# Hash bits of masked attention heads: column-half projection, one VectorE instruction, and placement by small transfers

**Trace summary.** One profiled execution on the slowest core, in us unless ns is written; L12 is line 12 of the kernel. 1 busy time (PEld: TensorE's weight loads), 2 busy tenths in 40 slices (PEclk: granted clock), 3 DMA queues, 4 the chain that ended last, 5 costly groups with the idle time before them and its releaser, 6 DMA issues. The chain is left out here.

```text
span 726.7 us, 11879 instructions
## 1 busy us (share of the span) xinstructions
PE 690.4 (95%) x3796; PEld 541.9 (75%) x3796; DVE 385.0 (53%) x828; ACT 391.9 (54%) x797; POOL 298.1 (41%) x260
## 2 busy tenths in 40 slices
PE   5899999999999998999999999999999989999986
PEld 4667666766776756888888888888888978888864
DVE  4888888888888856111112111211112757886571
ACT  3777776677777655323333333333333656676663
POOL 6655655655565201544534454445443012332110
PEclk9999999999999999999999999999999999999999
DMA  4112211111220493200000000000000000000102
GB/s 155 45 55 78 85 55 54 54 54 55 90 71 11 93 336 103 58 0 0 0 0 0 0 0 0 0 0 0 0 0 10 21 0 2 0 1 30 59 2 87
DMA packets 25196, 30.28 MB, mean 42 GB/s; under 512 B 8784, under 2 KB 19152, under 8 KB 25168
## 3 DMA queue, kind: packets, MB, share of 16 engines
q1 hardware_dynamic: 25168, 29.93, 12.9%
HBM read 26.78 MB, written 3.15 MB: 41 GB/s over the span
## 5 line engine op out<-in xcount | busy, mean ns | idle before, releaser
L885 DVE SCALAR_TENSOR_TENSOR hid_l<-psT,hid_h 128x512 fp32r<-128x512 f32 x48 | 33.2, 691 | 212.1 <-ACT hid_h L861 212.1
L909 POOL TENSOR_TENSOR w_l<-w_raw,w_h 128x512 fp32r<-128x512 f32 x48 | 61.9, 1290 | 134.7 <-ACT w_h L852 134.7
L409 ACT ACTIVATE probs<-psS,scale_bias 128x768 f32<-128x768 f32 x96 | 95.1, 991 | 36.9 <-DVE scale_bias L490 36.4
L480 DVE TENSOR_REDUCE negmax<-psS 128x1 f32<-128x768 f32 x96 | 91.5, 953 | 9.5 <-PE psS L317 5.1
L330 PE MATMUL psT<-ident,probs 128*128 128x128 f32 x576 | 84.1, 277 | 3.8 <-ACT pt L418 1.8
L330 PEld LDWEIGHTS psT<-ident,probs 128*128 128x128 f32 x576 | 66.4, 141 | 21.3 <-issue 9.6
L852 ACT ACTIVATE w_h<-w_raw 128x512 fp32r (+1 forms) x48 | 30.3, 631 | 95.2 <-PE psS L818 95.2
L316 PE MATMUL psS<-k_hh,q_lh 128*128 128x384 f32 x192 | 73.8, 385 | 4.2 <-ACT probs L409 2.0
L807 PE MATMUL psT<-x_h,w_h 128*128 x192 | 74.8, 390 | 0.7 <-DVEq L877 0.7
L807 PE MATMUL psT<-x_h,w_l 128*128 x192 | 74.8, 390 | 0.0
L807 PE MATMUL psT<-x_l,w_h 128*128 x192 | 74.8, 389 | 0.0
(11 more groups left out here) (184 smaller groups left out, 1453.3 us busy)
## 6 DMA issues: line engine op xcount, KB each, us to landing
raw<-qk SPq DMA_DIRECT2D x16, 768.0 KB, 4.7
w_raw<-w SPq DMA_DIRECT2D x16, 256.0 KB, 6.8
w_raw<-w SPq DMA_DIRECT2D x4, 1024.0 KB, 8.8
raw_v<-v_n SPq DMA_DIRECT2D x16, 192.0 KB, 2.3
out<-y_out SPq DMA_DIRECT2D x12, 256.0 KB, 2.0
wvg_raw<-wv SPq DMA_DIRECT2D x4, 128.0 KB, 3.1
wqk_raw<-wq SPq DMA_DIRECT2D x4, 128.0 KB, 2.8
wqk_raw<-wk SPq DMA_DIRECT2D x4, 128.0 KB, 2.7
```

Of the source, the lines that this page charges most:

```text
L409: nc.scalar.activation(probs[j % 3][:].rearrange("p (c n) -> p c n", c=2), psS[:, score_slot(p, j), :, 0:HALF], ACT.Exp, bias=scale_bias[: ...
L480: nc.vector.tensor_reduce(negmax[:, p, j:j + 1], psS[:, score_slot(p, j), :, 0:HALF], AXIS.XY, ALU.max, negate=True).then_inc(rowmax_ready, 1)
L909: nc.gpsimd.tensor_tensor(w2_l[s][:].rearrange("p a b -> p (a b)"), w2_raw[:, f, :], w2_h[s][:].rearrange("p a b -> p (a b)").bitcast(F32) ...
```

**Old kernel.**

| what | value |
|---|---|
| time, median of 3 runs | 727.9 us (727.56 to 729.34) |
| the profiled execution: its own time, span | 728.61 us, 726.7 us |
| busy share of the span: PE, PEld, DVE, ACT, POOL | 95%, 75%, 53%, 54%, 41% |
| granted TensorE clock, mean over the span | 0.995 of full speed (2.4 GHz) |
| row maxima `negmax` that start in 30 to 220 us | 72, that is 12 heads in 190 us |
| one DVE copy `pt<-psT` of 128x384 from PSUM | 0.55 us |
| DMA engines from the start | busy without a gap from 1 to about 10 us |
| `pj` (64 KB) from issue to landing | 1.8 us |
| size of one `raw<-qk` and one `raw_v<-v_n` load | 768 KB, 192 KB |

**Task.**

```python
q_bits = (np.einsum('bhsd,dk->bhsk', q, proj) > 0)      # proj is 64 x 6
k_bits = (np.einsum('bhsd,dk->bhsk', k, proj) > 0)
mask = q_bucket[:, :, :, None] == k_bucket[:, :, None, :]   # buckets: the 6 bits as a number
scores = scale * np.matmul(q, k.transpose(0, 1, 3, 2))
scores = np.where(mask, scores, -1000000000.0)
scores = scores - np.max(scores, axis=-1, keepdims=True)
attn = np.exp(scores)
attn = attn / (np.sum(attn, axis=-1, keepdims=True) + 1e-09)
return np.matmul(attn, v).astype(np.float32)
```

**Patch.** The projection becomes 64 columns wide (bits and negated bits of q in its first 12 columns, of k in columns 32 to 43; the negations are made once on VectorE). The hash of the first 384 rows of a head goes to PSUM partitions 0 to 63, that of the last 384 to partitions 64 to 127. One VectorE instruction over 128x384 turns both into bits, already scaled for the keys; it replaces two over 64x768 and the GpSimd multiplication. Four SBUF-to-SBUF transfers a head (12 partitions x 384 each) on the sync engine's queue carry the bits to rows 64 to 75 of `q_hb` and `k_lb`; the rows below are zeroed once at the start. The first head's q and k are loaded by two transfers, and ScalarE copies q ahead of k there.

```diff
SCALE = 1.0 / D ** 0.5
...
 R = 32
...
-def build_constants(nc, ctx, con, start_loads):
+def build_constants(nc, ctx, con, start_loads, mask_rows):
...
     rounded = ctx.enter_context(nc.semaphore("identity_rounded"))
...
     with nc.Block() as block:
...
         def _(sp):
...
                                     fill=-BIG, base=0, pattern=[[-1, P]], channel_multiplier=1).then_inc(made, 1)
+            pool.wait_ge(made, 4)
+            nc.gpsimd.memset(mask_rows[0], 0.0).then_inc(zeroed, 1)
+            pool.wait_ge(zeroed, 1)
...
         def _(dve):
+            for rows in mask_rows[1:]:
+                last = nc.vector.memset(rows, 0.0)
+            last.then_inc(cast, 1)
             dve.wait_ge(made, 4)
...
             nc.vector.memset(con["one"][:], 1.0).then_inc(cast, 1)
...
             nc.vector.tensor_copy(con["rep"][:].rearrange("p (n r) -> p n r", r=R),
                                   con["fold"][:].unsqueeze(1).to_broadcast([P, 4, R])).then_inc(cast, 1)
...
         def _(act):
...
         q8 = sb("q8", [D, S])
-        bits = sb("bits", [P, S], BF16)
         probs = [sb(f"probs{n}", [P, S]) for n in range(3)]
...
         rinv = sb("rinv", [P, 2, QT])
...
-        pj = sb("pj", [P, P])
+        least = sb("least", [P, 1])
+        factor = sb("factor", [P, 1])
+        pj = sb("pj", [P, D])
+        bits = sb("bits", [P, HALF])
...
         raw_in = [sem(f"raw_in{p}") for p in range(2)]
...
         cleared = sem("cleared")
...
         hashed = sem("hashed")
...
         first_k_rounded = sem("first_k_rounded")
...
         k_split = sem("k_split")
...
         scores_ready = sem("scores_ready")
...
         def start_loads(sp):
             sp.dma_start(pj[:], proj_2).then_inc(proj_in, 16)
-            load_qk(sp, 0, 0)
-        build_constants(nc, ctx, con, start_loads)
+            sp.dma_start(raw[0][:, 0:S], qk_2[0, :, 0:S]).then_inc(first_q_in, 16)
+            sp.dma_start(raw[0][:, S:2 * S], qk_2[0, :, S:2 * S]).then_inc(raw_in[0], 16)
+        def wait_q(eng, h, p):
+            if low_bound(h, 1):
+                eng.wait_ge(raw_in[p], half_count(h, p))
+            else:
+                eng.wait_ge(first_q_in, 16)
+        build_constants(nc, ctx, con, start_loads, [t[p][D:P, :].bitcast(F32) for p in range(2) for t in (q_hb, k_lb)])
         with nc.Block() as block:
...
             def _(sp):
...
+                def place_bits(h, p):
+                    if not exists(h):
+                        return
+                    sp.wait_ge(bits_made, h + 1)
+                    for c in range(2):
+                        for to, at in ((q_hb, 0), (k_lb, R)):
+                            sp.dma_start(to[p][D:D + 2 * NB, c * HALF:(c + 1) * HALF].bitcast(F32),
+                                         bits[c * D + at:c * D + at + 2 * NB, :]).then_inc(bits_placed, 16)
                 def next_loads(h, p):
-                    sp.wait_ge(kmask_ready, h + 1)
+                    sp.wait_ge(hashed, h + 1)
+                    sp.wait_ge(q_split, h + 1)
                     sp.wait_ge(q_copied, h + 1)
-                    if not low_bound(h, 1):
+                    if low_bound(h, 1):
+                        sp.wait_ge(k_split, h)
+                    else:
                         sp.wait_ge(first_k_split, 1)
                     load_qk(sp, h + 2, p)
+                    place_bits(h + 1, 1 - p)
                     if low_bound(h, 1):
...
+                place_bits(0, 0)
                 for h in range(2):
...
                         next_loads(2 * i + p, p)
+                place_bits(LAST - 1, 1)
                 sp.wait_ge(pv_done, 2 * (LAST - 2))
...
                         return
-                    pe.wait_ge(raw_in[p], half_count(h, p))
+                    wait_q(pe, h, p)
                     if low_bound(h, 2):
...
                     for c in range(2):
-                        last = nc.tensor.matmul(psS[:, hash_slot(p), c, 0:HALF], pj[:],
+                        last = nc.tensor.matmul(psS[c * D:(c + 1) * D, hash_slot(p), 0, 0:HALF], pj[:],
                                                 raw[p][:, c * HALF:(c + 1) * HALF], start=True, stop=True)
...
                     if j == 0:
-                        pe.wait_ge(kmask_ready, h + 1)
+                        pe.wait_ge(q_split, h + 1)
                         pe.wait_ge(q_copied, h + 1)
-                        pe.wait_ge(q_bits_made, h + 1)
+                        pe.wait_ge(bits_placed, 64 * (h + 1))
                         if low_bound(h, 1):
+                            pe.wait_ge(k_split, h)
                             pe.wait_ge(exp_done, 6 * h - 1)
...
                         if below(h, LAST - 1):
-                            pe.wait_ge(q_bits_made, h + 2)
-                            pe.wait_ge(k_bits_made, h + 2)
+                            pe.wait_ge(bits_made, h + 2)
                     else:
...
                 def prologue():
-                    pe.wait_ge(proj_in, 16)
+                    keep_busy(nc, 4, con, psO[:, 0, :])
+                    pe.wait_ge(negated, 2)
                     hash_both(0, 0)
...
                 def round_q(h, p):
...
                         return
-                    act.wait_ge(raw_in[p], half_count(h, p))
+                    wait_q(act, h, p)
                     if low_bound(h, 2):
...
                 def prologue():
                     round_q(0, 0)
+                    copy_q(0, 0)
+                    act.wait_ge(raw_in[0], 16)
                     nc.scalar.activation(k_hh[0][:], raw[0][:, S:2 * S], ACT.Copy).then_inc(first_k_rounded, 1)
-                    copy_q(0, 0)
                 def head(h, p):
...
-                def query_bits(h, p):
-                    if not exists(h):
-                        return
-                    dve.wait_ge(hashed, h + 1)
-                    nc.vector.tensor_scalar(q_hb[p][D:P, :].rearrange("p (c n) -> p c n", c=2),
-                                            psS[D:P, hash_slot(p), :, 0:HALF], 0.0, q_comp[D:P, :],
-                                            ALU.is_gt, ALU.subtract).then_inc(q_bits_made, 1)
-                def key_bits(h, p):
+                def make_bits(h, p):
...
                     if low_bound(h, 1):
-                        dve.wait_ge(kmask_ready, h)
-                    nc.vector.tensor_scalar(bits[D:P, :].rearrange("p (c n) -> p c n", c=2),
-                                            psS[0:D, hash_slot(p), :, 0:HALF], 0.0, k_comp[0:D, :],
-                                            ALU.is_gt, ALU.subtract).then_inc(k_bits_made, 1)
+                        dve.wait_ge(bits_placed, 64 * h)
+                    nc.vector.tensor_scalar(bits[:], psS[:, hash_slot(p), 0, 0:HALF], least[:], factor[:],
+                                            ALU.is_ge, ALU.mult).then_inc(bits_made, 1)
                 def reciprocals(h, p):
...
                 def prologue():
-                    nc.vector.memset(q_comp[:], 0.0)
-                    nc.vector.memset(k_comp[:], 0.0).then_inc(cleared, 1)
+                    dve.wait_ge(proj_in, 16)
+                    nc.vector.tensor_scalar(pj[:, NB:2 * NB], pj[:, 0:NB], -1.0, None, ALU.mult).then_inc(negated, 1)
+                    nc.vector.tensor_scalar(pj[:, R:R + NB], pj[:, R + NB:R + 2 * NB], -1.0, None, ALU.mult
+                                            ).then_inc(negated, 1)
+                    nc.vector.memset(least[:], 0.0)
+                    nc.vector.memset(factor[:], 0.0).then_inc(cleared, 1)
                     dve.wait_ge(cleared, 1)
-                    nc.vector.memset(q_comp[D + 32:D + 32 + NB, :], 1.0)
-                    nc.vector.memset(k_comp[0:NB, :], 1.0).then_inc(cleared, 1)
-                    dve.wait_ge(cleared, 2)
-                    query_bits(0, 0)
-                    key_bits(0, 0)
+                    for c in range(2):
+                        nc.vector.memset(least[c * D + R:c * D + R + 2 * NB, :], TINY)
+                        nc.vector.memset(factor[c * D:c * D + 2 * NB, :], -1.0)
+                        nc.vector.memset(factor[c * D + R:c * D + R + 2 * NB, :], BIG).then_inc(cleared, 1)
+                    dve.wait_ge(cleared, 3)
+                    for c in range(2):
+                        nc.vector.memset(least[c * D:c * D + NB, :], TINY)
+                        nc.vector.memset(least[c * D + R:c * D + R + NB, :], 0.0)
+                        nc.vector.memset(factor[c * D:c * D + NB, :], 1.0)
+                        nc.vector.memset(factor[c * D + R:c * D + R + NB, :], -BIG).then_inc(cleared, 1)
+                    dve.wait_ge(cleared, 5)
+                    make_bits(0, 0)
                     dve.wait_ge(raw_in[0], 16)
...
                     turn(h - 1, 1 - p, 4)
-                    query_bits(h + 1, 1 - p)
-                    key_bits(h + 1, 1 - p)
+                    make_bits(h + 1, 1 - p)
                     reciprocals(h - 1, 1 - p)
...
                 def scale_q(h, p):
...
```

(39 more changed lines are left out.)

**Outcome.** New time over old: 0.9861, so faster.

The changed kernel takes 718.6 us (717.85 to 719.22) against 728.52 us for the kernel before on the same chip: a ratio of 0.9861, 95% interval 0.9845 to 0.9877, about 9.9 us less. The profiled executions are 728.61 and 719.22 us long (spans 726.7 and 717.3).

The account below looks back on a forecast made before the run. The prediction took TensorE's fixed order in the masked heads (busy 186.4 of 190 us) to set the pace. From 727.9 us it took 7.5 for stages and 2.8 for the start, 717.6; it predicted 717.5 us, range 712.5 to 723.

Parts of the forecast that it names:

- the stages: Masked heads: 15 stages of 0.65 us, 9.5 us in all, of which 7.5 us were counted as gain.
- the start: Before the first scores: bits wait behind loads to about 10 us; scores near 10.5 instead of 13.29, 2.8 us less.
- Size of the hash: TensorE in each head: four overlapping hash instructions cost about 0.75 us instead of 1.46, 0.7 us less on the path.
- What of it passes: Hash saving reaching the time: 0.65 us a stage over 15 stages, 9.5 us, of which 7.5 counted.
- discount of 2 us: Masked heads: only 7.5 of the 9.5 us counted, for waits that only partly shift.
- Both must shrink for the gain to pass.: Masked heads: VectorE ran level with TensorE, so both must get shorter; forecast 1.5 us less VectorE work a head.
- The bit instruction: VectorE in each head: one instruction of about 0.55 us, judged by the 128x384 PSUM copy, replaces 2.03 us.
- The placements in the stages: Transfers of bits between heads: about 9 us free against about 2 us a transfer, so they should be hidden.

**Why the prediction was right, and which terms were not.**

The time came out at 718.6 us where 717.5 was forecast (712.5 to 723), but that closeness is luck, because two wrong terms cancelled: the stages gave 11.0 us instead of 7.5, and the start lost 0.6 us instead of gaining 2.8. The direction and the mechanism in the stages were right. The stretch behind the heads was 1.0 us longer in the profiled execution: -11.0 + 0.6 + 1.0 = -9.4 us, which is the difference of the spans.

**The main cause is TensorE's shorter hash.** The two products of the hash now go to different column halves of the array and overlap: 0.66 us from the hash to the value products in the stage shown, against 1.46, in an engine that is busy for 98% of that stretch (186.4 of 190 us before). With the hash products issued twice, and everything else as changed, that time was 1.34 us, a stage 15.67 us (15.81 before, 15.02 changed), and the kernel took 729.18 us, a ratio of 1.0003 to the kernel before. Of the gain, 9.1 us went back in the stages; the rest of the loss, 1.3 us, was a later start.

**Size of the hash (forecast 0.75 us).** It measured 0.66 to 0.70 us. The model was right: the value products already alternated between column halves at 0.17 us an instruction, and four of those make 0.68; the forecast had written 0.75.

**What of it passes (forecast 0.65 us a stage over 15 stages, of which only 7.5 us were counted, for waits that shift partly).** This term was mis-sized, in two places. A stage gave 0.79 us, not 0.65, which makes 1.9 us over the 14 stages that gained. And the discount of 2 us, made for partly shifting waits, found almost nothing to stand for. (15 stages of 0.65 us are 9.75, not the 9.5 of the forecast; the stages of the first and the last head gained nothing, 13.01 to 13.03 and 13.30 to 13.32 us.) The gap between the first and the second exponential shrank from 5.27 to 4.41 us. Of that, 0.07 came back at the turn from one head to the next (1.87 to 1.94 us), where the wait grew only at every second head, in the middle heads from 1.93 to 1.98 us to 2.13 us and more. What it waits for there was not tried.

**"Both must shrink for the gain to pass."** Half right. A short hash alone is not enough: with it, and two bit instructions put back on VectorE, a stage took 15.85 us. But a smaller amount of VectorE work was not what was needed. VectorE was level with TensorE before, but much of its length was no work of its own. Its addition on 128x6 took 0.71 us, where it began inside a GpSimd subtraction and ended with it; this is the kernel before:

```profile
157.11 1.82 POOL L619 TENSOR_TENSOR q_lh<-q,q_hb 64x768 fp32r<-64x768 f32 x1 [1.93 <-ACT q_hb L434]
...
158.24 0.71 DVE L523 TENSOR_SCALAR sums_eps<-sums 128x6 f32<-128x6 f32 x1
```

157.11 + 1.82 is 158.93, and 158.24 + 0.71 is 158.95. In the changed kernel the bits are done before that subtraction starts, and the addition takes 0.16 us. With the two more bit instructions, it met the subtraction again, for 1.22 us, and the kernel took 733.64 us. With the same work but the reciprocals ahead of it, it took 720.95 us, with the stages of the changed kernel. So the 1.4 us that merging saved were not what shortened the stages; the merging kept VectorE clear of the collision, and a reordering alone would have done nearly the same. Nearly, because the three bit instructions of that run took 1.85 us, where the old two took 2.07, and already ended level with TensorE (153.66 and 153.73 us): the last 0.2 us a stage were not tried. Taking only the collision out of the kernel before, with TensorE's hash long, gave 0.17% (728.19 us, ratio 0.9983). The Trainium skill says in SBUF — State Buffer, Who interferes with whom, that a VectorE instruction in a two-port mode and a GpSimd instruction exclude each other for the whole of the one that came first, and counts the tensor-scalar form among those that can enter such a mode, under conditions on its operands. These ends, within 0.03 us of each other, agree; that this instruction was in such a mode no trace shows. Not every small instruction is held up: one on 128x1 that began at 153.04 us, inside a GpSimd instruction that ran to 153.29, took its usual 0.15 us.

**The bit instruction (forecast 0.55 us, from a copy of the same shape).** It takes 0.67 us. With 1.38 us of VectorE idle behind it, that cost nothing.

**The placements in the stages (forecast hidden).** Right. The bits are done about eleven us before the next head's scores, and TensorE's only wait for a placement in the whole trace is at the start.

**The start (forecast first scores near 10.5 us; 2.8 us less).** Wrong, and the failed step is the price of the placements. The forecast let them wait for the loads ahead, to about 10 us, and then left their own time almost out: even its own figure of about 2 us a transfer would have given 12 us, not 10.5. The loads had drained by 9.2 us (by 9.4, not about 10, in the kernel before) and held nothing up. Each of the four held the sync engine for 0.71 to 0.91 us, in a row from 9.18 to 12.37 us, and the last landed about 1.5 us later: 4.7 us from the bits to the scores, where the bits took 2.4 us by way of GpSimd before. With the four shared between two issuing engines and the next load held back, the first scores started at 13.00 instead of 13.91 us.

**The stretch behind the heads (+1.0 us, not in the sum).** The change did not touch it. In the kernel before, as in the changed one, the second mixing product ran at a reduced granted clock (a mean of 0.59 of 2.4 GHz from 274.6 to 278 us, 0.67 from 264 to 268), behind 2.62 and 3.06 us in which TensorE stood idle. In the kernel before with the reciprocals swapped it ran at full clock after the same 2.62 us idle, in 1.91 us instead of 3.28. Over the eight kernels profiled here, none of which changes anything behind the heads, this stretch took 462.1 to 466.7 us. The 1.0 us lies within that spread.

**What to carry to other kernels.**

Where one engine is busy for 98% of a stretch, a cut in its fixed order passes nearly in full (0.79 us of 0.80 here) if the engine beside it is not the longer one afterwards; subtract nothing for vague waits, but look for the one neighbour that is level. Before work is taken off that neighbour, see whether its long small instructions end together with one of GpSimd: their order may be most of what is wrong. Price small SBUF-to-SBUF transfers by the time for which each holds its issuing engine, in a row, and take them as hidden only where several microseconds are free, as between heads; at a start they are on the path.

**What the runs showed of the hardware that was not expected.**

- A placement of 18 KB over 12 partitions holds its issuing engine for 0.71 to 0.91 us (64 of them in the changed kernel); a load of 768 KB over 128 partitions holds it for 0.33 to 0.37 us (15 of them). Which property of the transfer makes the issue long was not tried.
- A VectorE instruction on 128x6 of 0.16 us took 0.71, or 1.22, when it began inside a GpSimd subtraction, and ended with it.
- Two issuing engines brought the end of the last issue from 12.37 to 11.57 us, and their transfers still meet: one that ScalarE was issuing while the sync engine issued a 768 KB load let the scores start 2.6 us later than with the load held back. The first of the two on ScalarE held it for 1.62 us, the second for 0.73. The Trainium skill, DMA: Bandwidth & Descriptors, Rules for kernel authors, says that spreading transfers over issuing engines saves only issue time, since they run on the same DMA engines. The saved issue time shows here, and the 2.6 us are in keeping with shared DMA engines.
